# Joining inverted 32-blocks into 64-blocks in a delta-rule attention kernel with two mixture layers

## The chip, the cores and the metric

The kernel runs on one core of one Trainium2 chip. The metric is the device time of one execution in microseconds (us); of several executions the median counts, and smaller is better.

## The reference

Three layers follow each other: an attention layer with a state that is updated at each step (delta rule), a dense layer, and a routed layer with eight experts.

```python
for t in range(S):                                   # B, H, S, D = 4, 8, 768, 48
    y[:, :, t] = einsum('bhd,bhde->bhe', q[:, :, t], state)
    v_old = einsum('bhde,bhd->bhe', state, k_n[:, :, t])
    state = state + bt * einsum('bhd,bhe->bhde', k_n[:, :, t], v[:, :, t] - v_old)
...
x = max(0.01 * h, h) @ w_out    where h = x @ w_in   # 3072 tokens, 384 -> 2048 -> 384
...
out[mask] = gate * sigmoid * (max(x[mask] @ w1[e], 0) @ w2[e])   # expert e of 8, 384 -> 1024 -> 384
```

## The kernel before

All arithmetic is in 32-bit floats. The 768 steps of the sequence are cut into six groups (g = 0 to 5) of 128. Within a group the recurrence becomes a triangular system per head: with 32 (batch, head) pairs, U = 32 units of 128 rows, and in each unit (I + L) W = R, where L is the strictly lower triangle of scaled key products, R = scaled values minus what the state already holds, and W the new rows. The units lie in two halves: a = 0 (16 units, r = 0 to 15) in natural order, and a = 1 in an order in which the four blocks of 32 rows are turned round, so that both halves can use different parts of the TensorE array.

The system is solved by blocks. On GpSimd (POOL) `invert` inverts the four 32x32 diagonal blocks of every unit by substitution: 62 small operations (lines 287 and 291), all blocks at once. On VectorE (DVE) `inverse` (line 676) transposes the result into the tile `tdt`. Then TensorE (PE) `solve` has STAGES = 7 steps: in the even steps (line 962) each unit multiplies one inverted 32-block with its 32 rows of R, giving 32 rows of W, and in the odd steps (line 971) the rows of W found so far are multiplied with keys products below the diagonal. Each step has 32 matmuls with 48 moving columns; the last odd step has 64. DVE and ScalarE (ACT) take each result out of PSUM (DVE lines 696 and 698, ACT line 526), and the next step waits for them.

Around this stand, for each group: `diag_scores` (line 895, products of 32-blocks of keys, groups 0 to 2 only) or `turn` (DVE line 667, four transposes, groups 3 to 5), `norms` (a chain of small DVE operations that ends at line 658 and starts POOL's inversion), `k_scores` and `q_scores` (line 905), `ks` (PE line 937, and DVE line 684, which subtracts what the state holds), `outputs` (lines 982 and 987) and `new_state` (line 997).

The dense layer of group g is cut into pieces and fills the time of the attention steps of group g + 1. A pair of token tiles has 48 pieces: 16 pieces of three matmuls (line 1018, 256 moving columns) that end in two alternating halves of the PSUM tile `hp`, and 32 pieces of one matmul (line 1038, 400 moving columns) that end in `x2p`. A group has two such pairs. ACT copies each 512 columns of `hp` out (line 543, semaphore `h_copied`), DVE applies the slope (line 727). A result in `x2p` is taken by DVE (line 732, `lg`, semaphore `lg_copied`) and then by ACT (line 550).

The order of all this is written out by a function `order(g)` that makes one list per group, and PE, DVE and ACT each walk the same list. So a piece of the dense layer that stands between two steps of `solve` on PE is what PE does while DVE and ACT carry the result over. What an engine finds in its list it does strictly in turn. The pieces are counted by `piece_us` (1.3 for a three-matmul piece, 0.67 for a one-matmul piece). After the last group come the routing plan and the experts in a loop over token tiles.

```python
elif f in (2 * NF1 - 1, 3 * NF1 - 1):                # DVE, mlp: last piece of a token tile
    dve.wait_ge(x2_mm, B * g + s + 1)
    dve.tensor_copy(lg[:, s, :], x2p[:, t, DM:DM + NL]).then_inc(lg_copied, 1)
...
if j == 0 and done + m >= 2:                         # PE, mlp: bank m % 2 of hp must be copied out
    pe.wait_ge(h_copied, done + m - 1)
```

Of the kernel before, what the change touches and what calls it, by code (L numbers as in the profile page):

```python
# [14 lines left out]
P = 128  # L15
# [31 lines left out]
STAGES = 2 * NB - 1  # L47
PAIR_PIECES = 3 * NF1
# [22 lines left out]
def order(g):  # L71
# [13 lines left out]
    if g == 0:  # L85
        mlp(100.0, NF1)
        mlp(2.0)
        out.append(("state", 0, 0))
        out.extend(("k", 1, s) for s in range(4))
        out.extend(("q", 1, s) for s in range(4))  # L90
        mlp(100.0, PAIR_PIECES)
    else:
        mlp(2.6)
        out.append(("gate", g - 1, 0))
        mlp(3.9)
        out.append(("rank", g - 1, 0))
        mlp(2.6)
    if g + 1 < NG:
        out.append(("inverse", g + 1, 0))
        out.append(("ks", g + 1, 0))  # L100
        mlp(2.6)
        for s in range(STAGES):
            out.append(("solve", g + 1, s))
            mlp(2.6 if s + 1 < STAGES else 2.0)
# [28 lines left out]

def block_rows(a, k):
# [5 lines left out]
def build(nc, kt, qt, k_rows, v_rows, k_blocks, beta_blocks, w_in, w_out, w_out_t, w_route, w1, w2, out):  # L140
    with ExitStack() as ctx:
# [8 lines left out]
        sizes = dict(mk=U * P, mq=U * P, kt=R * P, qt=R * P, k=U * D, v0=U * D, v1=U * D, tdt=U * BS, g=BS * BS, x=BS * BS,  # L150
# [12 lines left out]
        tdt = views["tdt"].rearrange("p (u i) -> p u i", u=U)  # L163
# [87 lines left out]
        v_scaled = sem("v_scaled"); inv_step = sem("inv_step"); tdt_ready = sem("tdt_ready")  # L251
        ks_mm = sem("ks_mm"); r_ready = sem("r_ready"); solve_mm = sem("solve_mm")
# [16 lines left out]
        def clear_x(eng, g):  # L269

            if g >= 1:
                eng.wait_ge(tdt_ready, g)
# [151 lines left out]
        def _(pool):  # L424
# [21 lines left out]
            pool.wait_ge(consts, 15)  # L446

# [27 lines left out]
            for g in range(NG):  # L475
                if g + 2 < NG:
                    clear_x(pool, g + 2)
                    scale_v(g + 2)
                    invert(pool, g + 2)
# [29 lines left out]
        def _(act):  # L509
# [9 lines left out]

            def solve(g, s):  # L520
                if s % 2 == 0:
                    k = s // 2
                    blk = block_rows(1, k)
                    for half in range(2):
                        act.wait_ge(solve_mm, 2 * STAGES * g + 2 * s + half + 1)
# [64 lines left out]
            for g in range(NG):  # L590
                for kind, gg, n in ORDER[g]:
                    if kind == "mlp":
                        mlp(g, n)
                    elif kind == "solve":
# [34 lines left out]
        def _(dve):  # L629
            def norms(g):  # L630
# [3 lines left out]
                if g < TURNED:  # L634
                    dve.wait_ge(diag_mm, g + 1)
                    if g >= 1:
                        dve.wait_ge(inv_step, INV * g)
                    banks = x2p if g < 2 else hp
# [22 lines left out]
            def turn(g, q):  # L661

                if q == 0:
                    dve.wait_ge(inv_step, INV * g)
                    dve.wait_ge(k_copied, 4 * g + 4)
# [5 lines left out]
            def inverse(g):  # L671

                dve.wait_ge(inv_step, INV * (g + 1))
                if g >= 1:
                    dve.wait_ge(solve_mm, 2 * STAGES * g)
                dve.transpose(tdt.rearrange("p u i -> p i u"), x_sb.rearrange("p c i -> p i c")).then_inc(tdt_ready, 1)  # L676

# [9 lines left out]
            def solve(g, s):  # L687
                k = (s + 1) // 2
                for half in range(2):
                    dve.wait_ge(solve_mm, 2 * STAGES * g + 2 * s + half + 1)  # L690
                    for a in range(2):
                        blk = block_rows(a, k)
# [114 lines left out]
            inverse(0)  # L807
# [4 lines left out]
            for g in range(NG):  # L812
                for kind, gg, n in ORDER[g]:
                    if kind == "mlp":
                        mlp(g, n)
                    elif kind == "inverse":
                        inverse(gg)
# [60 lines left out]
        def _(pe):  # L878
# [62 lines left out]
            def solve(g, s):  # L941
                k = (s + 1) // 2
                for half in range(2):
                    if s == 0:
                        if g >= 1:
                            pe.wait_ge(r_ready, 4 * (g - 1) + 2 * half + 2)
                        else:
                            pe.wait_ge(v_scaled, 1)
                            pe.wait_ge(q_copied, 4)
                        pe.wait_ge(tdt_ready, g + 1)  # L950
                    elif s % 2:
                        pe.wait_ge(w_copied[0], 2 * NB * g + 2 * (k - 1) + half + 1)
                        pe.wait_ge(w_copied[1], 2 * NB * g + 2 * (k - 1) + half + 1)
                    else:
                        pe.wait_ge(r_updated, 4 * (NB - 1) * g + 4 * (k - 1) + 2 * half + 2)
# [232 lines left out]
```

## Time and profile before

| what | value |
|---|---|
| median of 3 runs | 1104.72 us (1102.81 to 1104.79) |
| the profiled execution | 1104.59 us, of it 1102.9 us from the first to the last instruction |
| PE busy (matmuls) | 1042.9 us, 95% of the span |
| DVE, POOL, ACT busy | 339.3, 285.8 and 182.2 us |
| mean granted TensorE clock | 0.964 of full speed |

The page of the profile gives busy times by engine, 40 slices of the span, the chain of work that ended last, and the costliest groups of instructions. "PEld" is the loading of weights into the array, which runs beside matmuls. Each 32-bit matmul of the program leaves two matmul records and two weight-load records, so "x64" in a row of PE stands for 32 matmuls. [...] "issue" means that the engine waited for nothing that the profile shows.

### The profile page before, as it was taken

How to read it: one execution, taken by the hardware profiler on the slowest of the kernel's cores; microseconds unless marked ns; L12 is line 12 of the kernel's file. 1: busy time of each engine (PE TensorE's matmuls, PEld its weight loads, DVE VectorE, ACT ScalarE, POOL GpSimd, SP SyncE). 2: the span in 40 equal slices, each digit the busy share in tenths (PEclk: the TensorE clock that was granted, in tenths of full speed). 3: DMA queues.
4: the chain of work that ended last, by engine and by line, in shares of the span. 5: the costliest groups of instructions: out<-in, count | busy, mean ns of one | idle time of the engine just before them, and what ended most of it. 6: DMA issues, size and time to landing. Idle time of an engine off the chain costs nothing.

```text
span 1102.9 us, 22266 instructions
## 1 busy us (share of the span) xinstructions
PE 1042.9 (95%) x9497; PEld 813.4 (74%) x9497; DVE 339.3 (31%) x768; ACT 182.2 (17%) x358; POOL 285.8 (26%) x419
## 2 busy tenths in 40 slices
PE   6379998999999999999999999999599999999996
PEld 5278687687777788688768776776487878788784
DVE  6622253253624444252616210312211111111110
ACT  4212121121311121122102110110001101010100
POOL 0307601850096007710482000101312101101010
PEclk8579998999999999999999999999799999999998
DMA  6754210520501141022000066000245241011110
GB/s 140 188 133 130 58 30 11 107 57 3 116 1 33 27 82 34 1 59 49 11 1 30 7 243 238 29 0 15 94 147 201 96 148 36 28 41 33 40 36 11
DMA packets 65938, 75.80 MB, mean 69 GB/s; under 512 B 23119, under 2 KB 53553, under 8 KB 65824
## 3 DMA queue, kind: packets, MB, share of 16 engines
q1 hardware_dynamic: 58480, 50.77, 18.4%
q0 software_dynamic: 6912, 23.63, 5.9%
q8 instruction: 65, 1.06, 0.4%
q10 hardware_dynamic: 464, 0.20, 0.1%
q14 instruction: 17, 0.14, 0.0%
HBM read 58.55 MB, written 11.83 MB: 64 GB/s over the span
## 4 chain that ended last, share of the span: by engine, by line
PE 93%; DVE 4%; issue 1%; DMA 1%; ACT 0%; POOL 0%; SPq 0%; DVEq 0%; POOLq 0%
PE x2p L1038 24%; PE hp L1018 23%; PE x2p L1141 14%; PE hp L1151 13%; PE att L971 3%; PE att L962 3%; PE att L905 2%; PE att L987 2%; PE att L982 2%; PE att L937 2%; DVE arena L287 1%; DVE arena L291 1%; PE hp L1125 1%; PE hp L905 1%; PE hp L997 1%
## 5 line engine op out<-in xcount | busy, mean ns | idle before, releaser
L1038 PE MATMUL x2p<-wout,late 128*128 128x400 f32 x768 | 265.8, 502 | 0.0
L1038 PEld LDWEIGHTS x2p<-wout,late 128*128 128x128 f32 x768 | 144.0, 190 | 104.4 <-issue 0.2
L1141 PEld LDWEIGHTS x2p<-arena 128*128 128x128 f32 x1344 | 156.9, 194 | 8.1 <-ACT arena L609 1.0
L1141 PE MATMUL x2p<-arena 128*128 128x128 f32 x1344 | 157.2, 278 | 0.6 <-ACT arena L609 0.6
L1151 PE MATMUL hp<-arena 128*128 128x384 f32 x448 | 149.1, 486 | 0.0
L1018 PE MATMUL hp<-arena,win 128*128 128x256 f32 x576 | 132.7, 387 | 1.6 <-DVE arena L639 1.6
L1018 PE MATMUL hp<-late,win 128*128 128x256 f32 x576 | 128.6, 381 | 0.0
L1018 PEld LDWEIGHTS hp<-arena,win 128*128 128x128 f32 x576 | 109.4, 193 | 18.1 <-issue 1.7
L1151 PEld LDWEIGHTS hp<-arena 128*128 128x128 f32 x448 | 82.9, 190 | 51.9
L1018 PEld LDWEIGHTS hp<-late,win 128*128 128x128 f32 x576 | 108.4, 190 | 16.2
L727 DVE SCALAR_TENSOR_TENSOR late<-late 128x512 f32<-128x512 f32 x96 | 73.8, 769 | 146.0 <-ACT late L543 145.6
L499 POOL DMA_INDIRECT out<-arena,token x28 | 28.0, 1000 | 262.1 <-DVE arena L874 262.1
L543 ACT COPY late<-hp 128x512 f32<-128x512 f32 x96 | 56.2, 585 | 206.1 <-PE hp L1018 206.1
L287 POOL TENSOR_TENSOR arena<-arena 128x31 f32<-128x31 f32 (+15 forms) x155 | 87.1, 562 | 12.1
L291 POOL TENSOR_TENSOR arena<-arena 128x31 f32<-128x31 f32 (+15 forms) x155 | 86.5, 558 | 12.2
L460 POOL DMA_INDIRECT slots<-late,slot_i x24 | 23.8, 991 | 195.9 <-DVE slot_i L786 190.7
L452 POOL TENSOR_TENSOR arena<-arena,nrm_rows 128x1536 f32<-128x1536 f32 x5 | 13.8, 2764 | 221.0 <-DVE dd L658 221.0
L874 DVE TENSOR_SCALAR arena<-hp,weight 128x384 f32<-128x384 f32 x28 | 17.3, 618 | 173.5 <-PE hp L1151 173.5
L624 ACT ACTIVATE arena<-x2p 128x512 f32<-128x512 f32 x28 | 16.7, 597 | 270.5 <-PE x2p L1141 270.5
L962 PE MATMUL att<-arena 32*32 32x48 f32 x1536 | 40.4, 208 | 21.5 <-DVE arena L676 19.3
L962 PEld LDWEIGHTS att<-arena 32*32 32x32 f32 x1536 | 36.6, 110 | 30.9 <-issue 30.8
L732 DVE COPY lg<-x2p 128x16 f32<-128x16 f32 x24 | 4.2, 174 | 170.0 <-PE x2p L1038 169.5
(145 smaller groups left out, 802.7 us busy)
## 6 DMA issues: line engine op xcount, KB each, us to landing
arena<-in_w SPq DMA_DIRECT2D x8, 1536.0 KB, 16.8
arena<-in_w POOLq DMA_DIRECT2D x8, 1536.0 KB, 9.3
arena<-slots SPq DMA_DIRECT2D x29, 193.0 KB, 2.4
arena<-in_qt SPq DMA_DIRECT2D x12, 384.0 KB, 6.6
late<-in_w_out_t SPq DMA_DIRECT2D x6, 512.0 KB, 5.5
win<-in_w_in SPq DMA_DIRECT2D x6, 512.0 KB, 4.3
wout<-in_w_out SPq DMA_DIRECT2D x4, 768.0 KB, 5.7
arena<-in_kt SPq DMA_DIRECT2D x7, 384.0 KB, 4.8
```

What stands on the lines that cost most here:

```text
L287: eng.tensor_tensor(pv, x_sb[:, 0:n_c, j:j + 1].broadcast_to([P, n_c, n_i]), g_sb[:, j:j + 1, j + 1:BS].broadcast_to([P, n_c, n_i]), ALU.m ...
L291: eng.tensor_tensor(xv, xv, pv, ALU.subtract).then_inc(inv_step, 1)
L499: pool.indirect_dma_start(out, bass.IndirectOffsetOnAxis(token[:, 0:1].bitcast(U32), 0), y_sb, None, bounds_check=N - 1, oob_is_err=False) ...
L543: act.copy(ht[:, 2 * m:2 * m + 2, :].rearrange("p f t -> p (f t)"), hp[:, m % 2, :]).then_inc(h_copied, 1)
L727: dve.scalar_tensor_tensor(hv, hv, 0.01, hv, ALU.mult, ALU.max).then_inc(h_ready, 1)
L905: ins = pe.matmul(banks[:, a, (r - 4 * s) * P:(r - 4 * s + 1) * P], kts[a * HI:a * HI + D, r, :], moving[a * HI:a * HI + D, r, :], start=T ...
L962: ins = pe.matmul(att[blk, 2 * half + a, (r - half * RH) * D:(r - half * RH + 1) * D], tdt[blk, a * R + r, :], v_sb[g % 2][blk, a, r, :], ...
L971: ins = pe.matmul(att[blk, 2 * half + a, (r - half * RH) * D:(r - half * RH + 1) * D], mk[rows_in[a], a * R + r, blk], w_sb[rows_in[a], a, ...
L1018: ins = pe.matmul(hp[:, m % 2, j * PAIR_T:(j + 1) * PAIR_T], win[:, k, f * P:(f + 1) * P], xt[g % 2][:, k, pair * PAIR_T:(pair + 1) * PAIR ...
L1038: ins = pe.matmul(x2p[:, t, 0:DM + NL], ht[:, f, t * P:(t + 1) * P], wout[:, f, :], start=(f == 0), stop=(f == NF1 - 1))
L1141: ins = pe.matmul(x2p[:, m // 4, (m % 4) * P:(m % 4 + 1) * P], w1_sb[e % NW][:, k, m * P:(m + 1) * P], xt2[:, k, :], start=(k == 0), stop= ...
L1151: ins = pe.matmul(hp[:, 0, 0:DM], h2[:, m, :], w2_sb[e % NW][:, m, :], start=(m == 0), stop=(m == NF2 - 1))
```

## The change

For groups 1 to 5 two neighbouring inverted 32-blocks A and B, with the block C of L between them, are joined into the inverse of the 64-block: its lower corner is -B C A. The new tile `td` (64 columns per unit) holds these 64-blocks. DVE lays the inverted 32-blocks into it with four transposes, one per 32 partitions (`lay`, n = 0 to 3, line 747 of the changed kernel), and one more transpose (n = 4, line 750) puts the untransposed order into `tn`, which shares its memory with the key products `g`. On PE `cross(g, 0)` (line 1072) multiplies C with A: 64 matmuls of 32x32 with 32 moving columns, which write all four blocks of 32 partitions of one PSUM bank. ACT copies the result with its sign turned (line 570). `cross(g, 1)` (line 1075) multiplies with B, 64 matmuls again, and DVE (line 758) and ACT (line 575) copy the corners into `td`. `solve` then has three steps in place of seven, with 32 matmuls each: 64x64 block times 64 rows of R (line 1095), 64x64 block of key products times W (line 1097), and again line 1095. Group 0 keeps its seven steps (`solve_0`).

In `order(g)` the pieces of the dense layer are spread anew: `ks` stands seven three-matmul pieces later (in the list of group 0, four one-matmul pieces earlier), two or more pieces stand behind each `lay`, four or five one-matmul pieces behind each step. On POOL `invert` stands ahead of `scale_v` (groups 2 to 5), and `clear_x`, which clears the tile that the inverse is built in, waits for the fifth transpose.

```diff
+        spacing = 2.6
+    if g + 1 < NG:
+        for q in range(NB):
+            if q == NB - 1:
+                out.append(("ks", g + 1, 0))
+            out.append(("lay", g + 1, q))
+            mlp(spacing)
+        out.append(("cross", g + 1, 0))
+        out.append(("lay", g + 1, NB))
         mlp(2.6)
-    if g + 1 < NG:
-        out.append(("inverse", g + 1, 0))
-        out.append(("ks", g + 1, 0))
-        mlp(2.6)
-        for s in range(STAGES):
+        out.append(("cross", g + 1, 1))
+        mlp(3.2)
+        for s in range(3):
             out.append(("solve", g + 1, s))
-            mlp(2.6 if s + 1 < STAGES else 2.0)
+            mlp(2.6 if s < 2 else 2.0)
+        if g == 0:
+            mlp(100.0, PAIR_PIECES + NF1)
...
+            def cross(g, n):                                   # ACT
+                if n == 0:
+                    act.wait_ge(cross_mm, 2 * g - 1)
+                    act.activation(cross_sb.rearrange("p r i -> p (r i)"), att[:, 0, :], ACT.Copy, scale=-1.0).then_inc(cross_copied, 1)
...
+            def lay(g, n):                                     # DVE
+                if n == 0:
+                    dve.wait_ge(inv_step, INV * (g + 1))
...
+                if n < NB:
+                    blk, cols = slice(n * BS, (n + 1) * BS), slice(n % 2 * BS, (n % 2 + 1) * BS)
+                    dve.transpose(td[blk, :, cols].rearrange("p u i -> p i u"),
+                                  x_sb[blk, :, :].rearrange("p c i -> p i c")).then_inc(tdt_ready, 1)
+                else:
+                    dve.transpose(tn.rearrange("p u c -> p c u"), x_sb).then_inc(tdt_ready, 1)
...
+            def cross(g, n):                                   # PE
+                if n == 0:
+                    pe.wait_ge(tdt_ready, laid_out(g, NB))
+                    pe.wait_ge(r_ready, 4 * g)
+                else:
+                    pe.wait_ge(tdt_ready, laid_out(g, TURNS))
+                    pe.wait_ge(cross_copied, g)
+                for r in range(R):
+                    for q in range(NB):
+                        u, other = q % 2 * R + r, q ^ 1
+                        blk, far = slice(q * BS, (q + 1) * BS), slice(other * BS, (other + 1) * BS)
+                        if n == 0:
+                            ins = pe.matmul(att[blk, 0, r * BS:(r + 1) * BS], mk[far, u, blk],
+                                            td[far, u, other % 2 * BS:(other % 2 + 1) * BS], start=True, stop=True)
+                        else:
+                            ins = pe.matmul(att[blk, 1, r * BS:(r + 1) * BS], tn[blk, u, :], cross_sb[blk, r, :], start=True, stop=True)
+                ins.then_inc(cross_mm, 1)
```

How the order moves, at three places. First PE, in the list of group 1, from `ks` (L937, in the changed kernel L1022) of group 2 on; L1018 and L1038 are the dense layer (now L1142 and L1162), L962 and L971 the steps of `solve`. Before:

```order
L937 MATMUL att<-arena 128x96 x16
L1018 MATMUL hp<-late,win 128x256 x6
L962 MATMUL att<-arena 32x48 x32
L1018 MATMUL hp<-late,win 128x256 x6
L971 MATMUL att<-arena 32x48 x32
L1018 MATMUL hp<-late,win 128x256 x6
L962 MATMUL att<-arena 32x48 x32
L1018 MATMUL hp<-late,win 128x256 x6
L971 MATMUL att<-arena 32x48 x32
L1018 MATMUL hp<-late,win 128x256 x3
L1038 MATMUL x2p<-wout,late 128x400 x2
L962 MATMUL att<-arena 32x48 x32
```

In the changed kernel (L1072 and L1075 are the two cross products, L1095 and L1097 the three steps, L1106 the outputs):

```order
L1022 MATMUL att<-arena 128x96 x16
L1142 MATMUL hp<-late,win 128x256 x6
L1072 MATMUL att<-arena 32x32 x64
L1162 MATMUL x2p<-wout,late 128x400 x4
L1075 MATMUL att<-arena 32x32 x64
L1162 MATMUL x2p<-wout,late 128x400 x5
L1095 MATMUL att<-arena 64x48 x32
L1162 MATMUL x2p<-wout,late 128x400 x4
L1097 MATMUL att<-arena 64x48 x32
L1162 MATMUL x2p<-wout,late 128x400 x4
L1095 MATMUL att<-arena 64x48 x32
L1162 MATMUL x2p<-wout,late 128x400 x3
```

Before, the list goes on with L1038 x4, L971 x64, L1038 x4, L962 x32 and L1038 x3; 13 matmuls of L1038 stand between `ks` and the outputs. Now 20 of them stand there.

Second DVE at the same place: the last transpose ahead of the first cross product stands behind the four subtractions of `ks` (L767), and the transpose into `tn` (L750) behind that:

```order
L810 SCALAR_TENSOR_TENSOR late<-late 128x512 [waits h_copied]
L767 TENSOR_TENSOR arena<-arena,att 128x2x192 [waits ks_mm,v_scaled]
L767 TENSOR_TENSOR arena<-arena,att 128x2x192 [waits ks_mm] x3
L747 STREAM_TRANSPOSE arena<-arena 32x32x32
L810 SCALAR_TENSOR_TENSOR late<-late 128x512 [waits h_copied]
L750 STREAM_TRANSPOSE arena<-arena 128x32x32
L758 COPY arena<-att 32x16x32 [waits cross_mm]
```

Before, one transpose (L676) stood ahead of the subtractions, and nothing but them between `ks` and the first step.

Third PE behind the scores of the next group (L905, now L990), in the lists of groups 1, 2 and 3. Before:

```order
L905 MATMUL att<-arena 128x128 x16
L905 MATMUL hp<-arena 128x128 x8
L905 MATMUL att<-arena 128x128 x16
L1038 MATMUL x2p<-wout,late 128x400 x15
L1018 MATMUL hp<-late,win 128x256 x48
```

Now:

```order
L990 MATMUL att<-arena 128x128 x16
L990 MATMUL hp<-arena 128x128 x8
L990 MATMUL att<-arena 128x128 x16
L1162 MATMUL x2p<-wout,late 128x400 x8
L1142 MATMUL hp<-late,win 128x256 x48
```

The seven matmuls that moved ahead of the outputs are missing here. On ACT the order at this place is the same as before: behind the scores the root of the next group's norms (L564), then the copy of the token tile (L608, which waits for DVE's `lg`), then the copies out of `hp` (L601):

```order
L559 COPY arena<-att 128x2x512 [waits k_mm] x2
L559 COPY arena<-hp 128x2x512 [waits k_mm]
L559 COPY arena<-att 128x2x512 [waits k_mm]
L564 ACT_TABLE_LOAD
L564 ACTIVATE root<-arena 128x32 [waits diag_ready]
L608 COPY late<-x2p 128x384 [waits lg_copied]
L601 COPY late<-hp 128x512 [waits h_mm] x8
```

## Rows read from the trace of the kernel before

**Rows 1.** The page: busy time of PE, and the 40 slices of PE and its clock.

```profile
PE 1042.9 (95%) x9497; PEld 813.4 (74%) x9497; DVE 339.3 (31%) x768; ACT 182.2 (17%) x358; POOL 285.8 (26%) x419
...
PE   6379998999999999999999999999599999999996
...
PEclk8579998999999999999999999999799999999998
```

**Rows 2.** The chain that ended last, in order of time: start us, us, what (pieces).

```profile
137.74 3.55 PE att L937 x32
...
238.81 1.48 PE att L962 x64
240.29 2.79 PE hp L1018 x12
243.08 1.48 PE att L971 x64
...
260.29 3.20 PE att L971 x128
...
270.07 3.50 PE att L982 x32
...
288.86 10.27 PE x2p L1038 x30
299.13 20.72 PE hp L1018 x96
319.85 21.49 PE x2p L1038 x64
```

**Rows 3.** Timeline of PE, 175 to 200 us: start, us, ..., [idle before and releaser].

```profile
176.26 1.26 PE L895 MATMUL hp<-arena 48*32 48x32 f32 x127 [0.77 <-ACT late L543]
179.59 1.41 PE L895 MATMUL hp<-arena 48*32 48x32 f32 x128 [2.06 <-issue]
183.05 0.21 PE L895 MATMUL hp<-arena 48*32 48x32 f32 x1 [2.06 <-issue]
183.19 5.65 PE L982 MATMUL att<-arena 112*112 112x128 f32 x32
...
192.29 1.61 PE L997 MATMUL hp<-arena 128*48 128x48 f32 x64
```

**Rows 4.** Stretches: us, busy by engine (records), granted clock, DMA share, GB/s.

```profile
173.00:180.00 7.00, 4.17 (x187) 3.47 (x188) 1.34 (x3) 0.81 (x2) 0.00 (x0) 1.00 0.01 2
180.00:187.00 7.00, 4.94 (x114) 4.69 (x110) 2.69 (x8) 0.26 (x1) 0.00 (x0) 0.52 0.02 6
187.00:194.00 7.00, 7.00 (x145) 6.81 (x145) 0.63 (x3) 2.02 (x2) 5.99 (x6) 0.99 0.30 58
```

**Rows 5.** DVE: one group of the lines, then its timeline behind `ks` of group 1.

```profile
L667 DVE STREAM_TRANSPOSE arena<-arena 32x1024 f32<-32x1024 f32 x12 | 23.2, 1933 | 0.1
...
141.33 1.02 DVE L684 TENSOR_TENSOR arena<-arena,att 128x384 f32<-128x384 f32 x2 [0.51 <-PE att L937]
```

**Rows 6.** Timeline of DVE and ACT behind the scores of group 3.

```profile
291.02 7.77 DVE L667 STREAM_TRANSPOSE arena<-arena 32x1024 f32<-32x1024 f32 x4
...
298.83 0.26 ACT L518 ACTIVATE root<-arena 128x32 f32<-128x32 f32 x1 [11.11 <-DVE arena L667]
...
301.60 0.17 DVE L732 COPY lg<-x2p 128x16 f32<-128x16 f32 x1
...
301.81 0.48 ACT L550 COPY late<-x2p 128x384 f32<-128x384 f32 x1 [2.72 <-DVE lg L732]
302.18 0.59 ACT L543 COPY late<-hp 128x512 f32<-128x512 f32 x1
```

**Rows 7.** Timeline of POOL: the ends of the inversions of groups 1 and 3.

```profile
128.58 0.27 POOL L291 TENSOR_TENSOR arena<-arena 128x31 f32<-128x31 f32 x1
128.80 2.77 POOL L452 TENSOR_TENSOR arena<-arena,nrm_rows 128x1536 f32<-128x1536 f32 x1
...
347.34 0.27 POOL L291 TENSOR_TENSOR arena<-arena 128x31 f32<-128x31 f32 x1
```

More of the change, by code:

```diff
@@ L47, with solved, stored_w, updated_r @@
 STAGES = 2 * NB - 1
+HALF = P // 2
+TURNS = NB + 1
+def solved(g):
+    return 0 if g == 0 else 2 * STAGES + 6 * (g - 1)
+def stored_w(g):
+    return 0 if g == 0 else 2 * NB + 4 * (g - 1)
+def updated_r(g):
+    return 0 if g == 0 else 4 * (NB - 1) + 4 * (g - 1)
+def laid_out(g, n):
+    return 1 if g == 0 else 1 + TURNS * (g - 1) + n
 PAIR_PIECES = 3 * NF1
@@ L131, with half_rows @@
 ORDER = [order(g) for g in range(NG)]
+def half_rows(a, k):
+    lo = (k if a == 0 else 1 - k) * HALF
+    return slice(lo, lo + HALF)
 def block_rows(a, k):
@@ L446, in _ @@
             pool.wait_ge(consts, 15)
+            pool.memset(views["td"], 0.0).then_inc(td_clear, 1)
             def scale_v(g):
@@ L518, in roots @@
                 act.activation(root[:, :], g_diag, ACT.Sqrt).then_inc(rooted, 1)
+            def cross(g, n):
[3 more added lines that the diff above has]
+                else:
+                    act.wait_ge(cross_mm, 2 * g)
+                    for q in (1, 3):
+                        blk = slice(q * BS, (q + 1) * BS)
+                        ins = act.copy(td[blk, R:U, 0:BS], att[blk, 1, :].rearrange("p (r i) -> p r i", r=R))
+                    ins.then_inc(joined[1], 1)
             def solve(g, s):
@@ L593, in _ @@
                         mlp(g, n)
+                    elif kind == "cross":
+                        cross(gg, n)
                     elif kind == "solve":
@@ L689, in solve @@
                 for half in range(2):
[L690 removed]
+                    dve.wait_ge(solve_mm, solved(g) + 2 * s + half + 1)
                     for a in range(2):
[L692 removed]
+                        blk = block_rows(a, k) if g == 0 else half_rows(a, k)
                         ps = att[blk, 2 * half + a, 0:RH * D]
@@ L815, in _ @@
                         mlp(g, n)
-                    elif kind == "inverse":
-                        inverse(gg)
+                    elif kind == "lay":
+                        lay(gg, n)
+                    elif kind == "cross":
+                        cross(gg, n)
                     elif kind == "ks":
@@ L939, in ks, with solve_0 @@
                     ins.then_inc(ks_mm, 1)
-            def solve(g, s):
+            def solve_0(s):
                 k = (s + 1) // 2
@@ new lines, in solve @@
+            def solve(g, s):
+                k = (s + 1) // 2
+                for half in range(2):
+                    if s == 0:
+                        for a in range(2):
+                            pe.wait_ge(joined[a], g)
+                    elif s == 1:
+                        for a in range(2):
+                            pe.wait_ge(w_copied[a], stored_w(g) + half + 1)
+                    else:
+                        pe.wait_ge(r_updated, updated_r(g) + 2 * half + 2)
+                    pe.sem_inc(pe_passed, 1)
+                    for r in range(half * RH, (half + 1) * RH):
+                        for a in range(2):
+                            blk, first = half_rows(a, k), half_rows(a, 0)
+                            res = att[blk, 2 * half + a, (r - half * RH) * D:(r - half * RH + 1) * D]
+                            if s % 2 == 0:
+                                ins = pe.matmul(res, td[blk, a * R + r, :], v_sb[g % 2][blk, a, r, :], start=True, stop=True)
+                            else:
+                                ins = pe.matmul(res, mk[first, a * R + r, blk], w_sb[first, a, r, :], start=True, stop=True)
+                    ins.then_inc(solve_mm, 1)
@@ L1086, in _ @@
             for s in range(STAGES):
-                solve(0, s)
+                solve_0(s)
                 if s == 0:
@@ L1103, in _ @@
                         mlp(g, n)
+                    elif kind == "cross":
+                        cross(gg, n)
                     elif kind == "ks":
```

60 lines of the change are left out of this document (37 added, 23 removed).

## The prediction

> **What bounds the kernel now.** I read the page first: PE is busy 95% of the span, and from the third slice to the 28th it is at 9 tenths almost everywhere at full clock [rows 1]. These slices are the attention groups with the dense layer between. So I went to the chain that ended last, whose pieces for group 2 stand in [rows 2]: it is PE work without a hole, pieces of the dense layer alternating with steps of the solve. What the reader is to see there: the waits for DVE and ACT are already covered, so fewer steps gain what PE itself spends on them, and no latency of a step. Then I read every place where PE did pause [rows 3], what the clock did there [rows 4], and last the engines that a pause could come from in the new order [rows 5 to 7].
>
> **The solve: what goes.** Per group 1 to 5, six of the seven steps take 1.48 us (L962 and L971 x64) and the double one 3.20 us [rows 2]: 6 x 1.48 + 3.20 = 12.08 us of PE. Each step also cuts the dense layer: six matmuls of L1018 between two steps take 2.79 us [rows 2], while in one run 96 records take 20.72 us [rows 2], so 12 take 2.59: a cut costs 0.20 us. Five steps in place of seven save 0.4 us.
>
> **What comes.** Three steps of 64x64. The trace has none. From below: L971 with 32-column blocks, 1.48. From above: 16 matmuls of L937 move 96 columns against 128 weight columns in 3.55 us, as long as 16 of L982 with 128 moving columns (3.50) [rows 2], so the loading of 128 weight columns sets their pace, 0.22 us each. Two 64-column blocks sit in different halves of the array, so 16 pairs at half of 0.22 take 1.8. L997, 48 columns each way, takes 1.61 for as many matmuls [rows 3], between the two. I take 1.8: the weights (64 columns) are now wider than what moves (48). Two cross products of 64 small matmuls: nearest is L895, 32 moving columns, 64 matmuls in 1.26 to 1.41 us [rows 3]; I take 1.3. If all four blocks run at once at the pace of L962, it would be 1.48 x 32/48 = 1.0. If they take turns, a matmul costs 2 x 1.48/32 x 32/48 = 0.062 us and a product 3.95; this end is a rival below. New sum: 3 x 1.8 + 2 x 1.3 = 8.0. Per group 12.08 - 8.0 + 0.4 = 4.5, for five groups 22.5 us less.
>
> **A new wait at the first cross product.** It needs the fourth transpose, which stands on DVE behind the subtractions. When `ks` ends, DVE still has two subtractions, 1.0 us, and the transpose, 1.93 us [rows 5]: 3.0 with the hand-over. PE has two three-matmul pieces, 2.79 us, in groups 2 to 5: a wait of 0.3. In the list of group 0 it has only two matmuls of L1038, 2 x 0.67 (21.49 us for 32 [rows 2]) + 0.2: a wait of 1.5. Together 2.7 us more. The other transposes stay covered: group 1's inversion ends at 128.85 [rows 7], three transposes later it is 134.7, and `ks`, which began at 137.74 [rows 2] and stands four L1038 earlier now, begins at 135.0 and has its first result later still. In group 3 the inversion ended at 347.6 [rows 7], and in the changed kernel `scale_v` (2.77 us [rows 7]) no longer stands ahead of it, which is earlier than its place in the list needs. The copies between the new steps, two per engine at 0.6 us each like ACT's 128x512 copy (0.59 [rows 6]), are shorter than the four or five L1038 behind each step (2.9 us and more). SP's and POOL's transfers keep their order; `ks` and the outputs come some microseconds later beside the pieces, and the loads behind them have over 20 us to spare, so I cost them at nothing. One memset more on POOL at the start lies in its long wait for DVE: nothing.
>
> **What is late next.** The seven L1038 that now fill the steps are taken from behind the scores, where they covered something. There DVE runs the four transposes from 291.02, ACT the root, DVE the norms, and only then DVE's `lg` (301.60), ACT's copy of it (301.81) and the first copy out of `hp`, which ends at 302.77 [rows 6]. PE needs that copy at its third pair of three-matmul pieces. Before: L1038 from 288.86 for 10.27 us, then 24 records of L1018 at 20.72/96, so it needs the copy at 304.31 and has 1.5 us in hand [rows 2, 6]. Now seven L1038 are missing, 4.7 us, and DVE's chain starts at the same scores. PE stands for 4.7 - 1.5 = 3.2 us. This happens in the lists of groups 1, 2 and 3 (in list 0 there are no transposes behind the scores, in list 4 no next group): 9.6 us more.
>
> **Instruction supply.** Between the two pauses of `diag_scores` lie 128 matmul records and as many weight loads, 256 instructions [rows 3]; each pause is 2.06 us with nothing to wait for. [...] Counted through both built programs (four instructions for a matmul, one for a wait that stands alone), with the places of rows 3 as the start, `diag_scores` of group 2 holds two whole such stretches before and one after: 2.06 less. One cross product, the second of group 3, fills a stretch exactly: 2.06 more. [...] Net nothing.
> [...]
>
> **The clock.** From 173 to 180 us PE was busy 4.17 of 7 us at clock 1.00, then the clock fell to 0.52 for the next 7 us although the work there could have filled PE, then it was back at 0.99 [rows 4]; L982 took 5.65 us there and 3.50 elsewhere [rows 2, 3]. A fall costs 7 x 0.48 = 3.4 us, somewhat less where it overlaps the pause, say 3.0. What PE did before it fell: pauses of 0.77 and 2.06 us and small blocks of `diag_scores` between them [rows 3]. The new pauses are longer, 3.2 us, but the work on both sides fills the whole array, so not each need end in a fall. I take two of three: 6.0 more; the bounds are none and three (9.0).
>
> **Sum.** 1104.6 (the profiled execution, 0.1 under the median of 1104.7) - 22.5 + 2.7 + 9.6 + 0 + 6.0 = 1100.4 us.
>
> **Rivals.**
> - The pauses behind the scores come, but the clock holds: 1094.4. For it: full-array work on both sides. Against: rows 4. Chance 0.17. If the pauses do not come either (DVE's chain starts earlier than I think), 1084.8; rows 6 leave little room, 0.08.
> [...]
> - The cross products take turns, because four row blocks write one PSUM bank; before, two row blocks always wrote two banks. Ten products at 3.95 in place of 1.3 are 26.5 more: 1126.9, slower. It decides from about 0.65 us per product. Against: they write different partitions. 0.05. [...]
> - The change leaves the steps as they were: the order of PE shows three in place of seven, so 0.02, and 1104.6.
>
> **How the numbers follow.** My forecast, with one to three falls of the clock (1097.4 to 1103.4), has 0.55. No change is within 0.2% (2.2 us, about what a measurement can tell): 1102.5 to 1106.9. Of the forecast's 0.55, with the 1.5 us or so that steps and waits can be off, 0.36 lie below that, 0.15 inside, 0.04 above; the first rival's 0.25 is faster; the second gives 0.02 same and 0.11 slower; the third is slower, the last the same. Faster 0.61, same 0.19, slower 0.20. The range: from below, no fall and steps at 1.48 (15 x 0.32 = 4.8) give 1089.6; from above, the pauses of supply nearly in full, 1110. That leaves out 0.08 below and some 0.10 above.
>
> **What would show it.** Right: PE's cross products near 1.3 us and steps near 1.8; idle time of PE ahead of the three-matmul pieces, three times some 3.2 us, released by ACT's copy out of `hp`, in the lists of groups 1 to 3; idle time at the first cross product released by DVE's transpose; one pause of 2.06 in `diag_scores`; the granted clock at 0.5 behind the long pauses. Wrong: no idle time behind the scores, cross products over 2 us, or pauses of issue in every group.

## The result, and the profile after it

The changed kernel takes **1114.31 us** (median of 11 runs, 1109.17 to 1119.19), the kernel before 1106.02 us in the runs beside it (11 runs, 1102.81 to 1113.07): ratio 1.0067, 95% interval 1.0045 to 1.0089. It is slower by some 8 us, where 4 us less were forecast and the range ended at 1110. The profiled execution of the changed kernel took 1111.57 us, its span 1109.6 against 1102.9 before.

The page: busy time by engine, and the 40 slices of PE and of its clock.

```profile
PE 1028.6 (93%) x9177; PEld 798.8 (72%) x9177; DVE 361.2 (33%) x738; ACT 181.0 (16%) x353; POOL 285.9 (26%) x420
...
PE   6369998999899898999899999999599999999996
...
PEclk8689999999999998999999999999799999999999
```

Against [rows 1] PE has 14.3 us less to do, and yet the span is 6.7 us longer: PE idles some 21 us more. The slices that were 9 throughout now hold some 8s.

What PE waited for (engine and line, releaser: us in all, times, longest), without the waits of the start and the end:

```profile
PE hp L1142 <- ACT late L601: 9.7, 3, 3.2
...
PE att L1072 <- DVE arena L747: 4.9, 5, 1.9
...
PE x2p L1173 <- DVE oh L835: 3.0, 3, 1.2
```

The first line is the forecast pause behind the scores: three times 3.2 us at ACT's copy out of `hp` (L601, before L543). The second is the wait at the first cross product (L1072), forecast at 2.7. The third, at the rank products (L1173, a product of PE that numbers the tokens of each expert), is not in the forecast. A pause of supply of 2.09 us stands in group 3, as counted (its row is shown with e6_shift_97).

The timeline of PE in group 2, and behind the scores of group 3:

```profile
245.84 1.66 PE L1072 MATMUL att<-arena 32*32 32x32 f32 x128 [0.72 <-DVE arena L747]
247.43 2.95 PE L1162 MATMUL x2p<-wout,late 128*128 128x400 f32 x8
250.31 1.63 PE L1075 MATMUL att<-arena 32*32 32x32 f32 x128
251.87 3.63 PE L1162 MATMUL x2p<-wout,late 128*128 128x400 f32 x10
255.43 2.07 PE L1095 MATMUL att<-arena 64*64 64x48 f32 x64
...
288.20 5.64 PE L1162 MATMUL x2p<-wout,late 128*128 128x400 f32 x16
293.67 5.34 PE L1142 MATMUL hp<-late,win 128*128 128x256 f32 x24
302.24 17.32 PE L1142 MATMUL hp<-late,win 128*128 128x256 f32 x72 [3.22 <-ACT late L601]
```

The rows of neighbouring groups overlap by 0.07 us, so a step of 64x64 takes 2.07 less 0.07, 2.00 us from start to start, a cross product 1.59 and 1.56. Behind the scores 16 records of L1162 stand where [rows 2] has 30 of L1038. The 96 records of L1142 there take 25.72 us from their start to that of the next line (319.39), and 20.72 in [rows 2]. The pause is 3.2 of the difference; the rest, 1.8 us, is the clock, as the stretches before, in and behind it show (columns as in [rows 4]):

```profile
294.00:302.30 8.30, 5.08 (x25) 4.14 (x23) 6.50 (x14) 1.34 (x4) 1.24 (x2) 0.98 0.77 143
302.30:306.00 3.70, 3.70 (x10) 3.02 (x11) 2.50 (x2) 0.37 (x1) 3.31 (x6) 0.59 0.02 7
306.00:313.00 7.00, 7.00 (x34) 6.16 (x33) 2.00 (x3) 1.75 (x3) 6.06 (x13) 1.00 0.00 1
```

After the pause PE has work without a hole, and the granted clock is at the lower of the two levels that the trace shows: 0.50 from 302.4 to 305.0 us, 1.00 from 306 to 420. It falls behind each of the three pauses (0.50 from 425.0 to 431.5 and from 547.8 to 551.0 us behind the other two).

**Where the wait at the rank products comes from.** The gate is DVE's short chain that picks the expert of each token; it ends in the one-hot `oh` that the rank product needs. DVE in the list of group 2 (a piece of the dense layer ahead of the gate, L810, then `oh`, L835), then in the list of group 1; and POOL at the same times:

```profile
344.29 2.85 DVE L810 SCALAR_TENSOR_TENSOR late<-late 128x512 f32<-128x512 f32 x1 [3.03 <-ACT late L601]
...
348.16 0.19 DVE L835 TENSOR_TENSOR oh<-cand,top 128x32 f32<-128x32 f32 x1
...
223.89 2.64 DVE L835 TENSOR_TENSOR oh<-cand,top 128x32 f32<-128x32 f32 x1
```

```profile
343.82 2.77 POOL L498 TENSOR_TENSOR arena<-arena,nrm_rows 128x1536 f32<-128x1536 f32 x1
...
223.72 2.76 POOL L498 TENSOR_TENSOR arena<-arena,nrm_rows 128x1536 f32<-128x1536 f32 x1
```

L810 takes 0.69 us elsewhere; here it ends 0.55 us after POOL's scaling of v (L498) has ended at 346.59. In the list of group 1 L835, 0.19 us elsewhere, ends with it. The change put `scale_v` behind the inversion on POOL, and so on top of the gate. That was read as a gain in time and costed at nothing. The trace of before already held such a stretch, at a place where it cost PE nothing: POOL's scaling (L452) ran until 304.41, and a piece of the dense layer (L727, 0.69 us elsewhere) that began beside it took 2.15 us, to 304.96.

```profile
301.65 2.76 POOL L452 TENSOR_TENSOR arena<-arena,nrm_rows 128x1536 f32<-128x1536 f32 x1 [58.33 <-DVE dd L658]
...
302.81 2.15 DVE L727 SCALAR_TENSOR_TENSOR late<-late 128x512 f32<-128x512 f32 x1 [1.03 <-ACT late L543]
```

### The profile page after: what moved, and what is told of

It is laid out like the page before. It is cut to its first block, busy times and chain, and to the rows that moved or that the text cites. A ratio compares the mean times of both kernels' runs of the same rounds, so it can differ in the third digit from the quotient of the medians.

```text
span 1109.6 us, 21563 instructions
## 1 busy us (share of the span) xinstructions
PE 1028.6 (93%) x9177; PEld 798.8 (72%) x9177; DVE 361.2 (33%) x738; ACT 181.0 (16%) x353; POOL 285.9 (26%) x420
## 4 chain that ended last, share of the span: by engine, by line
PE 85%; DVE 10%; issue 2%; POOL 1%; ACT 1%; DMA 0%; POOLq 0%; SPq 0%; DVEq 0%
PE x2p L1162 22%; PE hp L1142 20%; PE x2p L1267 13%; PE hp L1277 13%; PE att L1111 2%; DVE arena L730 2%; PE att L990 2%; PE att L1095 2%; PE att L1106 2%; PE att L1022 2%; DVE arena L788 1%; DVE arena L747 1%; DVE arena L332 1%; DVE arena L336 1%; PE att L1097 1%
## 5 line engine op out<-in xcount | busy, mean ns | idle before, releaser
L1162 PE MATMUL x2p<-wout,late 128*128 128x400 f32 x768 | 269.1, 505 | 2.1 <-issue 2.1
L1162 PEld LDWEIGHTS x2p<-wout,late 128*128 128x128 f32 x768 | 143.8, 191 | 105.1 <-issue 2.8
L1142 PE MATMUL hp<-arena,win 128*128 128x256 f32 x576 | 133.1, 392 | 4.9 <-ACT late L601 3.2
L1142 PE MATMUL hp<-late,win 128*128 128x256 f32 x576 | 130.1, 386 | 6.4 <-ACT late L601 6.4
L1142 PEld LDWEIGHTS hp<-arena,win 128*128 128x128 f32 x576 | 112.7, 197 | 23.1 <-ACT late L601 3.6
L1142 PEld LDWEIGHTS hp<-late,win 128*128 128x128 f32 x576 | 111.2, 194 | 24.1 <-ACT late L601 7.3
L810 DVE SCALAR_TENSOR_TENSOR late<-late 128x512 f32<-128x512 f32 x96 | 75.8, 792 | 132.2 <-ACT late L601 131.5
L601 ACT COPY late<-hp 128x512 f32<-128x512 f32 x96 | 55.8, 585 | 190.8 <-PE hp L1142 190.7
L747 DVE STREAM_TRANSPOSE arena<-arena 32x1024 f32<-32x1024 f32 x20 | 44.4, 2219 | 2.0 <-POOL arena L336 1.6
L608 ACT COPY late<-x2p 128x384 f32<-128x384 f32 x24 | 11.5, 479 | 201.5 <-DVE lg L815 201.5
```

Source lines behind the costliest of these rows:

```text
L601: act.copy(ht[:, 2 * m:2 * m + 2, :].rearrange("p f t -> p (f t)"), hp[:, m % 2, :]).then_inc(h_copied, 1)
L747: dve.transpose(td[blk, :, cols].rearrange("p u i -> p i u"), x_sb[blk, :, :].rearrange("p c i -> p i c")).then_inc(tdt_ready, 1)
L810: dve.scalar_tensor_tensor(hv, hv, 0.01, hv, ALU.mult, ALU.max).then_inc(h_ready, 1)
L1142: ins = pe.matmul(hp[:, m % 2, j * PAIR_T:(j + 1) * PAIR_T], win[:, k, f * P:(f + 1) * P], xt[g % 2][:, k, pair * PAIR_T:(pair + 1) * PAIR ...
L1162: ins = pe.matmul(x2p[:, t, 0:DM + NL], ht[:, f, t * P:(t + 1) * P], wout[:, f, :], start=(f == 0), stop=(f == NF1 - 1))
```

## The experiments

In what follows a long piece is 6 records of the dense layer's first matrix (L1018, in the changed kernel L1142, 1.3 us), a short piece 2 records of the second (L1038, L1162, 0.67 us). The theory after the result: the steps gain, if less than forecast, and three covers (work of PE that fills the time while other engines run a chain) were lost by order alone, that behind the scores, that at the first cross product, and that of the gate. The rival: the new products themselves (their copies, their PSUM bank, DVE's longer list) bring the waits in any order.

### The order alone, moved far (e1_seven_later)

The kernel before, with its old steps:

```diff
         out.append(("rank", g - 1, 0))
-        mlp(2.6)
+        mlp(2.6 + 7 * 1.3)
```

> The kernel before with its order alone changed: in lists 1 to 4, `inverse`, `ks`, the seven steps and the outputs stand seven pieces of the dense layer later, as in the changed kernel; steps of 32 rows, no cross product. Theory (seven pieces less behind the scores uncover DVE's chain of transposes, norms and `lg`): PE stands some 3 us at the first copy out of hp in the lists of groups 1, 2 and 3, and the clock falls behind each; 3 x 3.2 + 3 x 2.3 (the stretch of 96 records behind each pause took 5.0, 6.3 and 5.2 us more in the changed kernel) = 16 us more than before, about 1121. Rival (the pauses come with the new steps, whose copies load ACT and DVE): no pause, within 2 us of before.

Measured: 1139.62 us, ratio to before 1.0293 (1.0259 to 1.0327), twice what was expected, because the edit moves twice as much: a long piece put ahead takes two short ones from behind the scores. The timeline of PE there:

```profile
296.81 0.94 PE L1038 MATMUL x2p<-wout,late 128*128 128x400 f32 x2
...
310.76 18.16 PE L1018 MATMUL hp<-late,win 128*128 128x256 f32 x72 [7.83 <-ACT late L543]
```

2 records are left of 30, so 14 short pieces are gone and not 7, and the pause is 7.8 us. The prediction's own rule, pieces x 0.672 - 1.5, gives 7.9. The pauses behind the scores come with the order and without any new product: there the rival falls. What was wrong is the expectation's number of pieces.

### Two more amounts (e5_move_2, e5_move_8)

```diff
-        mlp(2.6)
+        mlp(2.6 + 1 * 1.3)
```

> The kernel before with `inverse`, `ks`, the steps and the outputs one long dense piece later in lists 1 to 4. Seven long pieces left 2 records of the short pieces behind the scores where before had 30: a long piece takes two short ones away from there. So one takes 2 short pieces, 1.34 us, from a reserve of 1.5 us. Theory: no pause at the copy out of hp, the time of before within 2 us. Rival (any move of the outputs brings a pause): three pauses of 1.3 us and a fall of the clock behind some of them, 4 to 12 us more.

The second has 4 in place of the 1.

> As the last, with four long pieces: 8 short pieces fewer behind the scores. Theory: three pauses of 8 x 0.672 - 1.5 = 3.9 us each, 11.7 in all, between the 3.2 of the changed kernel (7 fewer) and the 7.8 of the first experiment (14 fewer: 14 x 0.672 - 1.5 = 7.9), and the clock falls behind each; with 2 to 3 us a fall 18 to 21 us over before, about 1126. Rival (the pause of 3.2 us in the changed kernel comes from its new copies): 14 fewer gave 7.8, so 8 fewer give what it would have without them, 3.9, or less than 3 if the reserve is larger than 1.5.

Measured: 1110.09 us, ratio 1.0033 (1.0006 to 1.0060), and 1128.30 us, ratio 1.0196 (1.0154 to 1.0237). Both edits took one long piece more than the expectations say (`mlp` goes on while a rest is left, and the sums leave one of rounding), as the records show: 22 and 10 are left of 30, so 4 and 10 short pieces are gone. The timelines of PE behind the scores, of the first and of the second:

```profile
295.30 7.66 PE L1038 MATMUL x2p<-wout,late 128*128 128x400 f32 x22
...
309.33 15.81 PE L1018 MATMUL hp<-late,win 128*128 128x256 f32 x72 [1.20 <-ACT late L543]
```

```profile
296.90 3.63 PE L1038 MATMUL x2p<-wout,late 128*128 128x400 f32 x10
...
310.91 18.31 PE L1018 MATMUL hp<-late,win 128*128 128x256 f32 x72 [5.20 <-ACT late L543]
```

| short pieces fewer behind the scores | pause by pieces x 0.672 - 1.5 | pause seen |
|---|---|---|
| 4 | 1.2 | 1.20 |
| 7 (the changed kernel) | 3.2 | 3.22 |
| 10 | 5.2 | 5.20 |
| 14 | 7.9 | 7.83 |

The changed kernel lies on the line of the old steps, so its pause owes nothing to its products. The expected numbers themselves (no pause, and 3.9) were missed for the miscount. The clock adds a second lesson. Behind the pauses of 1.2 us it held at 1.00, here over the first of them:

```profile
308.00:316.00 8.00, 6.80 (x32) 5.89 (x32) 5.66 (x6) 2.63 (x5) 7.53 (x7) 1.00 0.01 4
```

There the three pauses sum to 3.6 us. The time is 3.6 us over before by the ratio and 5.2 by the medians; the interval of the ratio, 0.7 to 6.6 us, holds both. Behind pauses of 5.2 and 7.8 it fell each time (to 0.50, from 311 to 315 us behind the first of each run), and the 96 records took 28.85 and 31.34 us at the first of the three places, against 20.88 where nothing interrupts them (e2_norms_behind), so 2.8 and 2.6 us go to the clock beside the pause.

### Norms behind the dense pieces (e2_norms_behind)

```diff
-                out.extend(("turn", g + 2, q) for q in range(NB))
+                out.extend(("turn", g + 2, q) for q in range(2))
+                mlp(100.0, -(-n // PAIR_PIECES) * PAIR_PIECES)
+                out.extend(("turn", g + 2, q) for q in range(2, NB))
+                mlp(2.6)
                 out.append(("norms", g + 2, 0))
```

> The changed kernel, but in the lists of groups 1 to 3 DVE and ACT take the copies for the last dense piece of the pair between the second and the third transpose, and the root and norms two pieces later. PE's own order is as in the changed kernel. Theory: the three pauses at the copy out of hp (9.7 us) go and with them the falls of the clock behind them (6.8 us more in the three stretches): 16.5 us less than the changed kernel, about 1097, under before by some 9. Rival (DVE and ACT have too much work there in any order): pauses of 2 us and more stay, and no more than 5 us are gained.

Measured: 1095.57 us, ratio to before 0.9904 (0.9868 to 0.9940), 18.7 us under the changed kernel's median. DVE behind the scores of group 3:

```profile
292.73 3.88 DVE L733 STREAM_TRANSPOSE arena<-arena 32x1024 f32<-32x1024 f32 x2
296.63 0.17 DVE L818 COPY lg<-x2p 128x16 f32<-128x16 f32 x1
296.83 3.90 DVE L733 STREAM_TRANSPOSE arena<-arena 32x1024 f32<-32x1024 f32 x2
```

`lg` now stands between the transposes, 3.9 us behind the first one's start, where it was 10.6 in [rows 6]; ACT's copies follow it, and PE runs through. None of the three pauses is left, and from 200 to 700 us the granted clock is 1.00. One order of two engines' lists, with PE's own order untouched, turns the change from slower to faster. It also moved two waits that it was not meant for: that at the first cross product grew from 4.9 to 6.0 us, and of those at the rank products one of 1.2 us was left.

### The scaling ahead of the inversion again (e3_scale_first)

```diff
-                    invert(pool, g + 2)
                     scale_v(g + 2)
+                    invert(pool, g + 2)
```

> The changed kernel with one thing undone: POOL scales v ahead of the inversion, as in the kernel before. Theory: the waits of PE at the rank products (1.2, 0.9 and 0.9 us, groups 2, 3 and 5) come from POOL's scaling of 2.77 us, which now stands where DVE works on the gate: each DVE instruction that begins in it ends just after it. Undone, no DVE instruction of the gate is stretched, the three waits go: 3.0 us less than the changed kernel. Rival (DVE reaches the gate late because of its own longer list of transposes): the waits stay, and the time with them.

Measured: 1110.89 us (12 runs), ratio to before 1.0031 (1.0002 to 1.0059), 3.4 us under the changed kernel. That is the expected size, but the two intervals overlap, and the profiled execution (1112.86 us) holds a stop of 6.2 us for supply at 71 us where the changed kernel has one of 0.2. So the rows have to decide. The rank products, of the changed kernel and of this one (busy, mean ns | idle before, releaser):

```profile
L1173 PE MATMUL x2p<-oh,upper 128*128 128x32 f32 x10 | 1.8, 266 | 3.0 <-DVE oh L835 3.0
```

```profile
L1173 PE MATMUL x2p<-oh,upper 128*128 128x32 f32 x10 | 1.5, 234 | 0.0
```

and DVE at the gate in the list of group 2 in this kernel, with POOL's scaling now far ahead of it:

```profile
348.16 0.76 DVE L810 SCALAR_TENSOR_TENSOR late<-late 128x512 f32<-128x512 f32 x1 [3.03 <-ACT late L601]
...
350.06 0.33 DVE L835 TENSOR_TENSOR oh<-cand,top 128x32 f32<-128x32 f32 x1
```

The waits are gone although DVE's list of transposes is as long as in the changed kernel: here the rival falls too. The waits at the first cross product stayed at 4.8 us, so these two are separate.

### All covers together (e4_all_covered)

The last two edits, and:

```diff
             mlp(spacing)
+        mlp(1.9 if g == 0 else 1.3)
         out.append(("cross", g + 1, 0))
         out.append(("lay", g + 1, NB))
         mlp(2.6)
         out.append(("cross", g + 1, 1))
-        mlp(3.2)
+        mlp(2.6)
```

> The changed kernel with three edits of order together: norms behind the dense pieces, scaling ahead of the inversion, and the first cross product one dense piece later (three of the short pieces in the list of group 0), with one short piece less behind the second. If the three kinds of waits are separate and each has its cover: 16.5 + 3.0 + 4.8 us (the waits at the first cross product) + 1.5 (a clock fall in group 1) less than the changed kernel, some 1086 to 1090 us, under before by 16 to 20. If they share one cause, or one takes the place of the other, less than 20 us under the changed kernel. By the count of instructions one pause of supply of some 2 us stays, at the first cross product of group 3.

(In the list of group 0 the 1.9 comes to two short pieces and a long one.)

Measured: **1089.31 us** (1083.95 to 1092.87), ratio to before 0.9842 (0.9805 to 0.9879), 25 us under the changed kernel and faster than both kernels. PE in three stretches, of the changed kernel and of this one:

```profile
200.00:320.00 120.00, 114.88 (x1086) 88.53 (x1087) 55.90 (x92) 23.48 (x38) 45.62 (x71) 0.99 0.26 56
320.00:440.00 120.00, 113.05 (x1071) 86.41 (x1070) 52.86 (x87) 22.66 (x37) 42.13 (x67) 0.97 0.19 41
440.00:560.00 120.00, 116.05 (x1091) 89.29 (x1090) 52.68 (x89) 23.08 (x37) 44.02 (x68) 0.99 0.14 28
```

```profile
200.00:320.00 120.00, 120.00 (x1110) 91.70 (x1109) 54.97 (x90) 23.74 (x38) 46.97 (x73) 1.00 0.25 54
320.00:440.00 120.00, 119.60 (x1109) 91.37 (x1108) 55.91 (x90) 24.22 (x39) 51.53 (x78) 1.00 0.20 41
440.00:560.00 120.00, 120.00 (x1108) 91.64 (x1107) 55.80 (x89) 23.74 (x38) 51.53 (x78) 1.00 0.14 28
```

PE is busy 359.6 of 360 us at full clock, where it was busy 344.0. So the waits were separate and each had its cover; none took the place of another. Before had none of these waits, so what is left against it, 18.3 us by the medians and 19.6 between the two profiled executions, is in the main what the new steps save: 17.4 us by their rows (see below), beside one pause of 2.06 us less in `diag_scores`. In both profiles PE ends the scores of group 1 at 118.1 us, so the start has no part in it. One expectation missed: the pause of supply of 2 us at the first cross product of group 3 did not come; there is a stop of 0.4 us at the second one. Why so short is open.

### Where the pause of supply stands (e6_shift_97)

```diff
+            for _ in range(97):
+                pe.sem_inc(pe_passed, 1)
             for s in range(STAGES):
                 solve_0(s)
```

> The changed kernel with 97 empty semaphore instructions on PE where it waits at the start, so that every later instruction of PE stands 97 places further in its stretch of 256. Theory (PE stops where a stretch of 256 instructions ran faster than the next can be had): the pause of issue of 2.1 us behind the second cross product of group 3, the only such product that filled a stretch, moves to group 4, whose second product now stands as that of group 3 did; diag_scores of group 2 keeps its one pause. The time stays. Rival (the pause has to do with group 3, its transfers or its tiles): it stays in group 3.

Measured: 1116.85 us in one execution, within the runs of the changed kernel. PE behind the second cross product of group 3 in the changed kernel:

```profile
372.15 1.42 PE L1075 MATMUL att<-arena 32*32 32x32 f32 x128
375.67 3.52 PE L1162 MATMUL x2p<-wout,late 128*128 128x400 f32 x10 [2.09 <-issue]
```

and in this one, of group 3, then of group 4:

```profile
377.56 1.44 PE L1075 MATMUL att<-arena 32*32 32x32 f32 x128
378.94 3.63 PE L1162 MATMUL x2p<-wout,late 128*128 128x400 f32 x10
...
499.39 1.59 PE L1075 MATMUL att<-arena 32*32 32x32 f32 x128
502.81 3.52 PE L1162 MATMUL x2p<-wout,late 128*128 128x400 f32 x10 [1.82 <-issue]
```

The pause moved from group 3 (2.09 us) to group 4 (1.82 us), and belongs to the place in the stretch of 256, not to the group. As expected, `diag_scores` of group 2 kept one pause (2.41 us).

### The shapes by themselves (e7_shapes)

The core of the edit (the full width stands for group 1; the others cut columns, rows or banks as the expectation says):

```diff
                     pe.sem_inc(pe_passed, 1)
+                    if s == 0 and half == 0:
+                        extra(g)
...
+                        elif g == 2:
+                            pe.matmul(res[:, 0:D // 2], td[blk, a * R + r, :], v_sb[g % 2][blk, a, r, 0:D // 2], start=True, stop=True)
+                        elif g == 3:
+                            pe.matmul(att[blk.start:blk.start + BS, 2 * (r // RH) + a, r % RH * D:(r % RH + 1) * D],
+                                      td[blk, a * R + r, 0:BS], v_sb[g % 2][blk, a, r, :], start=True, stop=True)
```

> The changed kernel with extra matmuls ahead of the first step, which the true ones overwrite: in group 1 the step's own 64x64 blocks with 48 moving columns, in group 2 with 24 moving columns, in group 3 with 32 of the 64 weight columns, in group 5 all 32 matmuls in one half of the array; in group 4 the second cross product once more, each of its four row blocks into a bank of its own. If the 64 weight columns set the pace of a step, 24 moving columns still take 2.0 us and 32 weight columns 1.5; if the moving columns do, 24 take about 1.1 and 32 weight columns 2.0. If the two halves run at the same time, one half alone takes twice as long, some 4 us. If one PSUM bank for four row blocks cost anything, four banks take under 1.29 us; if not, 1.3 to 1.7 as in the kernel.

Measured in one execution of 1125.43 us. PE's timeline: the step's own shape (L1084), 24 moving columns (L1086), 32 weight columns (L1088), the cross product in one bank (L1075) and in four (L1097), one half alone (L1092).

```profile
151.79 2.07 PE L1084 MATMUL att<-arena 64*64 64x48 f32 x64
...
259.20 2.05 PE L1086 MATMUL att<-arena 64*64 64x24 f32 x64
...
384.57 1.55 PE L1088 MATMUL att<-arena 64*32 64x48 f32 x64
...
501.55 1.61 PE L1075 MATMUL att<-arena 32*32 32x32 f32 x128
...
506.65 1.29 PE L1097 MATMUL att<-arena 32*32 32x32 f32 x128
...
624.58 1.29 PE L1075 MATMUL att<-arena 32*32 32x32 f32 x128
...
629.35 4.31 PE L1092 MATMUL att<-arena 64*64 64x48 f32 x63
```

Half the moving columns change nothing (2.05 us against 2.07), half the weight columns bring the step back to the 1.55 us of a 32-block step: the weight columns set the pace. One half of the array alone takes about twice as long (4.31 us, the end of it at the lower clock, 0.50 from 632.7 us on, so some 3.8 at the full one by the author's estimate), so the two halves do run together. The cross product into four banks takes 1.29 us (L1097) and the kernel's own into one bank 1.61 in the same group, but also 1.29 in group 5 (L1075 at 624.58): the bank does not set the pace. What makes it 1.4 to 1.7 in groups 1 to 4 of the changed kernel is left open.

## Why the prediction was wrong

The forecast took a sum of -4.2 us on the profiled execution; it came out at +7.0. The terms, in its own order:

- **What goes (12.08 us of steps a group)** stands as read; the seven steps are gone in every group.
- **What comes: this step failed first.** "I take 1.8" for a step and 1.3 for a cross product: measured 2.00 and 1.2 to 1.6. A group pays some 9.0 us in place of 8.0, and five groups save about 17.4 with the cuts (5 x (12.08 - 9.0 + 0.4)) in place of 22.5: 5 us. The reasoning was right, the weight columns set the pace, but the estimate halved the 0.22 us of a 128-column matmul. By the rows, 16 pairs at 32 and at 64 weight columns take 1.48 and 2.00 us: half of the columns costs far more than half of the time, which [rows 2] already held between L962 (1.48, 32 weight columns) and L937 (3.55, 128): a straight line between the two gives 2.17 for 64.
- **The wait at the first cross product**: forecast 2.7, measured 4.9. Its mechanism was right. The transpose is the mis-sized part: it takes 2.22 us, not the 1.93 of [rows 5] (it writes blocks that lie apart now; that this is the cause is the author's estimate, no run shows it by itself), some 0.3 of the 0.4 us that each wait is longer, as the page's group of the changed kernel shows (mean ns of one behind the bar):

```profile
L747 DVE STREAM_TRANSPOSE arena<-arena 32x1024 f32<-32x1024 f32 x20 | 44.4, 2219 | 2.0 <-POOL arena L336 1.6
```

  So there are four waits of 0.72 to 0.74, not 0.3, and one of 1.9, not 1.5, in group 1. Behind that last one the clock fell too, which was not in the sum: four records of L1162 took 3.04 us there and 1.53 ahead of it, 1.5 us more.

```profile
141.50:145.00 3.50, 3.50 (x39) 2.08 (x26) 0.80 (x1) 0.60 (x1) 0.95 (x1) 0.51 0.22 33
```

- **The scaling on POOL: the step that was missing.** "`scale_v` no longer stands ahead of it, which is earlier than its place in the list needs" looked at the inversion alone. Moved behind it, the scaling holds up DVE's gate, and PE waits 3.0 us at three rank products. Nothing was asked of what else runs at the scaling's new place.
- **The pauses behind the scores**: forecast 9.6, measured 9.7. This term was right in place, releaser, count and size, and the four amounts above show its rule.
- **Instruction supply**: forecast -2.06 in `diag_scores` and +2.06 in group 3, net nothing. Right in place and count: one pause less (2.18 us for the one left), one pause of 2.09 more. The size of the second was in part luck: behind the same product it took 1.00 us in e3_scale_first and 1.81 in e2_norms_behind. No run shows how fast a stretch of 256 may run before PE stops at its end; the runs show stops behind stretches of 1.3 to 1.6 us.
- **The clock**: forecast two falls of three at 3.0, 6.0 us. Three of three came, with 1.8 to 3.1 us each: 96 records took 25.89, 27.18 and 26.05 us, less 20.88 and 3.2. Together 6.8, and 1.5 in group 1. That 6.0 came near 6.8 is luck: there was one fall more, and each cost less.

The terms as measured, -17.4 + 4.9 + 3.0 + 9.7 + 0 + 8.3, make +8.5 us. The span grew by 6.7. Most of what is left lies ahead of the change: PE ended the scores of group 1 at 118.1 us before and at 116.5 after, with other falls of the clock at the start. So the sign was lost by four terms that each erred to the same side, and the largest error was the saving itself (5 us). One reading was wrong without bearing on the sum: PE's slices stand at 9 tenths from the fourth on, the third is at 7 [rows 1].

Of the **rivals** none came true as written. Pauses of supply in every group, 5 x 2.06 us, for which the upper end of the range stands, are shown by no run: the changed kernel has one, of 2.09 us. The turn-taking on one PSUM bank did not come: the cross products, in four row blocks of one bank, took 1.3 to 1.7 us, not the 3.95 of taking turns, and 1.29 us in one bank (group 5) as in four. The rival in which the pauses behind the scores do not come, 1084.8, lies near the 1089.3 that the kernel reaches once its covers are restored, but by luck: it holds 2.7 us of waits that are not there and a saving 5 us too large. The range failed at its upper end, which allowed for the pauses of supply and not for several terms a little worse at once.

## What to carry to other kernels

Work that is moved to fill one gap is taken from another: count, for the place it leaves, how many us of it stood over which chain, and put the pause at what is missing less the reserve; here that rule held to 0.1 us over four amounts. Then look at the lists of the engines in that chain, because putting two short copies between the transposes of a long run, 7 us earlier, gave back more than the whole loss. And when an instruction moves on one engine, ask what the other engines do at its new time, not only who waits for its result.

## What the runs showed of the hardware

- DVE's L810 and L835, begun while POOL ran its 2.77 us product, ended only 0.05 to 0.55 us behind it: L810 stretched from 0.69 to 2.85 us, L835 from 0.19 to 2.64. A transpose (L747, begun at 127.24 beside the same product of POOL, which ran from 127.16 to 129.92) took its usual 2.23 us. What sets the transpose apart from the two others is not shown.
- A matmul of the program leaves two records of PE and two of PEld: behind the scores the order of the changed kernel has 8 of L1162, the timeline x16, and the first 32 extra matmuls of e7_shapes (L1084) stand as x64 of PE and x64 of PEld. The four transposes of L1217 left x4 of each. Weight loads run beside matmuls: PE is busy 93% of the changed kernel's span and PEld 72%.
- 64 records of fp32 matmuls in two halves of the array take 1.55 us with 32 weight columns and 2.07 with 64, whether 24 or 48 columns move (2.05, 2.07).
- In the rows above ([rows 3], the changed kernel, e6_shift_97) PE stops for 1.8 to 2.2 us where 256 instructions have gone by in 1.3 to 1.6 us, and the stop moves with their count: 97 empty instructions took it from group 3 to group 4. The stop was shorter at the second cross product of group 3 in e3_scale_first (1.00 us) and in e4_all_covered (0.40); why is open.
- Behind the scores, the three pauses of 1.2 us left the granted clock at 1.00. Behind 17 of 18 pauses there of 3.2 us and more, in the profiles of the changed kernel and of five experiments, it went to the lower level, 0.50; in the changed kernel each cost 1.8 to 3.1 us. The one that kept the clock is the second of e7_shapes (1.00 from 428 to 440 us), and why is open. The length of a pause alone does not decide it: the pause of supply of 2.09 us in group 3 left the clock at 1.00, and behind the wait of 1.94 us at the first cross product of group 1 it fell (0.51 from 141.5 to 145.0 us).
